# 64-row passes of two neighbouring hidden columns, an in-place square and a later gate wait in a linear-attention and MoE kernel

### What is the reference?

```python
for t in range(S):                       # B=4, H=8, S=768, D=40
    m_new = np.maximum(f_gate[:, :, t] + m, i_gate[:, :, t])
    f_stab = np.exp(f_gate[:, :, t] + m - m_new)
    i_stab = np.exp(i_gate[:, :, t] - m_new)
    C = f_stab * C + i_stab * np.einsum('bhd,bhe->bhde', vt, kt)
    n = f_stab * n + i_stab * kt
    y[:, :, t] = sigmoid(o_gate[:, :, t]) * (C @ qt) / max(|n . qt|, 1)
x = y as (3072, 320)
h = x @ w_in                             # 320 -> 2048
g = np.maximum(h, 0) ** 2
x2 = g @ w_out                           # 2048 -> 320
# 8 experts, top 1: out[mask] = gate_w * (relu(x2 @ w1[e]) @ w2[e])
```

### What was edited?

In `first_product` the product of `win_lo`'s last rows with `xT_rest` was one 128-row pass for each f, which also gave low x low. It becomes a 64-row pass for each f. The two passes of an even f and of f + 1 are issued together at the end of the even f, one on array rows 0 to 63 and one on rows 64 to 127, into the two banks of `bank_h`; for that ScalarE writes the high part a second time, into rows 64 to 127 of the new `xT_rest_hi`. The low x low term is left out. `g` is squared in the buffer `relu`, so `relu` of step f waits for `g_lo` of step f - 2. VectorE's wait for the gate factors moves from ahead of its first tiles to its first use in them, and two state updates and the order of the first three tiles move.

```diff
-    xT_hi, xT_lo, xT_rest, relu, g, g_hi, g_lo = region(
+    xT_hi, xT_lo, xT_rest, relu, xT_rest_hi, g_hi, g_lo = region(
...
+    g = relu
...
             def weigh_k(b, c):
+                if n == 0:
+                    pool.wait_ge(tile_in[0], 64)
...
-                act.copy(xT_rest[:, c // TB, t], bank_x[:, 2 * P:3 * P]).then_inc(xhi_done, 1)
+                act.copy(xT_rest[:, c // TB, t], bank_x[:, 2 * P:3 * P])
+                act.copy(xT_rest_hi[KR:P, c // TB, t], bank_x[KR:P, 2 * P:3 * P]).then_inc(xhi_done, 1)
...
-                        need(act, g_ready, m * NF + step - 1)
+                        if m == BLOCKS - 1 and step >= 1:
+                            act.wait_ge(last_glo, step)
+                        else:
+                            need(act, glo_ready, m * NF + step - 1)
...
-            dve.wait_ge(gate_act, 5)
...
-                    if c < NC - 1 and n != 2:
+                    if c < NC - 1 and not (n in (1, 2)):
                         update_state(b, c)
...
-                for c, d in ((0, 1), (1, 1), (0, 2), (2, 1), (0, 3), (1, 2), (0, 4), (1, 3), (0, STEPS), (1, 4),
-                             (2, 2), (1, STEPS), (2, 3), (2, 4), (2, STEPS)):
+                for c, d in ((0, 1), (1, 1), (0, 2), (2, 1), (0, 3), (1, 2), (0, 4)):
+                    mix(0, c, d)
+                dve.wait_ge(gate_act, 5)
+                mix(0, 1, 3)
+                mix(0, 0, STEPS)
+                update_state(0, 1)
+                for c, d in ((2, 2), (1, 4), (2, 3), (1, STEPS), (2, 4), (2, STEPS)):
                     mix(0, c, d)
...
-                need(pe, relu_ready, m * NF + f - 1)
-                ins = three(bank_h[f % 2][:, 0:BT], ...
+                dst = bank_h[f % 2][:, 0:BT]
+                if f % 2 == 0:
+                    need(pe, relu_ready, m * NF + f - 1)
+                terms = [(win_hi[:, j, cols], xT_hi[:, blk, j, :]) for j in range(2)] + [(win_lo[:, j, cols], xT_hi[:, blk, j, :]) for j in range(2)]
+                terms += [(win_hi[:, j, cols], xT_lo[:, blk, j, :]) for j in range(2)] + [(win_hi[:, 2, cols], xT_rest[:, blk, :])]
+                for n, (w, x) in enumerate(terms):
+                    ins = pe.matmul(dst, w, x, start=(n == 0 and f % 2 == 0), stop=(n == len(terms) - 1 and f % 2 == 1))
+                if f % 2 == 0:
+                    need(pe, relu_ready, m * NF + f)
+                    ins = pe.matmul(dst, win_lo[0:KR, 2, cols], xT_rest[0:KR, blk, :], start=False, stop=True)
+                    after_it = slice((f + 1) * P, (f + 2) * P)
+                    pe.matmul(bank_h[1][:, 0:BT], win_lo[KR:P, 2, after_it], xT_rest_hi[KR:P, blk, :], start=True, stop=False)
...
-            keep_busy(bank_o[1], 2, HB)
-            mix(0, 1, STEPS)
             keep_busy(bank_o[1], 1, HB)
             mix(0, 2, 3)
+            mix(0, 1, STEPS)
```

More of the change, by code:

```diff
@@ L141, in build @@
     acts_at = top[0]
-    xT_hi, xT_lo, xT_rest, relu, g, g_hi, g_lo = region(
+    xT_hi, xT_lo, xT_rest, relu, xT_rest_hi, g_hi, g_lo = region(
         ("xT_hi", (P, 2, 2, BT), F32R), ("xT_lo", (P, 2, 2, BT), F32R), ("xT_rest", (P, 2, BT), F32R),
-        ("relu", (P, 2, BT), F32), ("g", (P, 2, BT), F32), ("g_hi", (P, RING, BT), F32R), ("g_lo", (P, RING, BT), F32R),
+        ("relu", (P, 2, BT), F32), ("xT_rest_hi", (P, 2, BT), F32R), ("g_hi", (P, RING, BT), F32R), ("g_lo", (P, RING, BT), F32R),
     )
@@ L1349, in _ @@
         def _(pe):
[L1350 to L1358, removed]
             def keep_busy(dst, times, wide=1):
@@ L1451, in first_product @@
                     pe.wait_ge(lo_split, win_pieces(f))
-                need(pe, relu_ready, m * NF + f - 1)
                 cols = slice(f * P, (f + 1) * P)
-                ins = three(bank_h[f % 2][:, 0:BT], lambda j: xT_hi[:, blk, j, :], lambda j: xT_lo[:, blk, j, :],
-                            lambda r: xT_rest[0:r, blk, :], lambda j: win_hi[:, j, cols],
-                            lambda j: win_lo[:, j, cols], False)
+                dst = bank_h[f % 2][:, 0:BT]
[10 more added lines that the diff above has]
+                    pe.matmul(bank_h[1][:, 0:BT], win_lo[KR:P, 2, after_it], xT_rest_hi[KR:P, blk, :], start=True, stop=False)
                 if not (m == 0) and f == RANKS_AT:
```

### What did one profiled run look like?

One profiled execution on the slowest core, in us unless ns is written; L12 is line 12 of the kernel. 1 busy time (PEld: TensorE's weight loads), 2 busy tenths in 40 slices (PEclk: granted clock), 3 DMA queues, 4 the chain that ended last, 5 costly groups with the idle time before them and its releaser, 6 DMA issues.

```text
span 804.0 us, 16371 instructions
## 1 busy us (share of the span) xinstructions
PE 767.6 (95%) x5146; PEld 716.0 (89%) x5147; DVE 588.8 (73%) x1364; ACT 253.8 (32%) x520; POOL 431.9 (54%) x588
## 2 busy tenths in 40 slices
PE   7999999999999999999999999998999999999994
PEld 6779999999999999999999999997888999989983
DVE  5866647895896887887887787586876767687772
ACT  3344344344344235335335234444000112021330
POOL 3859775555556545645655543357200355247893
PEclk9799999999999999999999999999999999999998
DMA  9788552334334333433333100545310162416650
GB/s 185 137 178 224 108 126 50 60 60 89 61 60 87 62 60 60 88 59 63 65 60 58 57 1 3 199 130 162 107 48 20 30 211 85 137 47 179 186 154 23
DMA packets 152564, 75.96 MB, mean 94 GB/s; under 512 B 107983, under 2 KB 146383, under 8 KB 152496
## 3 DMA queue, kind: packets, MB, share of 16 engines
q1 hardware_dynamic: 140304, 49.12, 29.8%
q10 hardware_dynamic: 9120, 17.30, 7.4%
q0 software_dynamic: 3072, 8.68, 2.9%
HBM read 63.15 MB, written 13.18 MB: 95 GB/s over the span
## 4 chain that ended last, share of the span: by engine, by line
PE 34%; issue 24%; DVE 21%; POOL 12%; ACT 4%; POOLq 1%; DVEq 0%; ACTq 0%
PE bank_h L1357 9%; PE bank_o L1513 8%; POOL expert_w L566 5%; PE bank_b L1425 5%; DVE terms L979 3%; DVE g L911 2%; POOL g_lo L642 2%; PE bank_c L1430 2%; POOL out_dram L657 2%; PE bank_o L1620 2%; DVE state L1141 2%; DVE decay L1071 2%; DVE probs L1078 2%; PE bank_c L1417 1%; PE bank_h L1593 1%
## 5 line engine op out<-in xcount | busy, mean ns | idle before, releaser
L642 POOL TENSOR_TENSOR g_lo<-g,g_hi 128x128 fp32r<-128x128 f32 x333 | 190.1, 598 | 152.3 <-ACT g_hi L726 152.2
L566 POOL TENSOR_TENSOR expert_w<-raw,expert_w 128x1024 fp32r<-128x1024 f32 (+2 forms) x48 | 105.2, 2217 | 110.8 <-ACT expert_w L696 110.7
L726 ACT CAST g_hi<-g 128x384 fp32r<-128x384 f32 x128 | 66.1, 516 | 244.9 <-DVE g L911 233.5
L1513 PE MATMUL bank_o<-wout_hi,g_hi 128*128 128x320 f32 x384 | 128.1, 334 | 4.3 <-POOL g_lo L642 3.1
L1513 PE MATMUL bank_o<-wout_hi,g_lo 128*128 128x320 f32 x384 | 119.0, 310 | 0.0
L1513 PE MATMUL bank_o<-wout_lo,g_hi 128*128 128x320 f32 x384 | 118.6, 309 | 0.0
L696 ACT CAST expert_w<-raw 128x1024 fp32r<-128x1024 f32 (+2 forms) x48 | 44.2, 980 | 186.3 <-PE bank_h L1597 126.5
L1620 PE MATMUL bank_o<-expert_w,hT_hi 128*128 (+1 forms) x432 | 97.8, 315 | 2.5 <-POOL expert_w L566 1.4
L911 DVE TENSOR_TENSOR g<-relu 128x384 f32<-128x384 f32 x128 | 77.2, 603 | 9.9 <-ACT relu L808 9.4
L979 DVE SCALAR_TENSOR_TENSOR terms<-x,gate_cols 128x320 f32<-128x320 f32 x144 | 82.1, 621 | 0.0
L1513 PEld LDWEIGHTS bank_o<-wout_hi,g_hi 128*128 128x128 f32 x384 | 72.6, 189 | 10.3 <-POOL g_lo L642 5.7
(11 more groups left out here) (280 smaller groups left out, 1596.1 us busy)
## 6 DMA issues: line engine op xcount, KB each, us to landing
forget_bc<-forget_rows SPq DMA_DIRECT2D x44, 256.0 KB, 4.6
raw<-in_moe_w_dram ACTq DMA_DIRECT2D x12, 512.0 KB, 3.7
raw<-in_moe_w_dram ACTq DMA_DIRECT2D x12, 480.0 KB, 6.7
ex_x<-regions SPq DMA_DIRECT2D x28, 192.0 KB, 2.3
q_in<-in_q_dram SPq DMA_DIRECT2D x24, 160.0 KB, 3.2
k_in<-in_k_dram SPq DMA_DIRECT2D x24, 160.0 KB, 3.9
v_in<-in_v_dram SPq DMA_DIRECT2D x24, 160.0 KB, 4.3
o_in<-in_o_gate_dram SPq DMA_DIRECT2D x24, 160.0 KB, 4.3
```

What stands on the lines that cost most here:

```text
L566: ins = pool.tensor_tensor(lo[:, here], raw[0:rows, slot, here], hi[0:rows, here].bitcast(F32), ALU.subtract)
L642: ins = pool.tensor_tensor(g_lo[:, r, here], g[:, s, here], g_hi[:, r, here].bitcast(F32), ALU.subtract)
L726: act.copy(g_hi[:, r, :], g[:, s, :]).then_inc(ghi_ready, 1)
L1513: ins = pe.matmul(bank_o[j][:, 0:DM], part[:, r, t], w[:, f, :], start=(f == 0 and n == 0), stop=(f == NF - 1 and n == 2))
```

### How fast was the old version?

| what | value |
|---|---|
| median of 3 executions (lowest to highest) | 807.36 us (806.31 to 807.71) |
| the profiled execution's own time, and its span | 805.78 us, 804.0 us |
| busy PE, DVE, ACT, POOL | 767.6, 588.8, 253.8, 431.9 us |
| mean granted TensorE clock | 0.987 |
| 22 to 50 us: clock, PE busy, DMA share | 0.82, 24.86 of 28 us, 0.92 |
| 203 to 267 us: clock, PE busy, DVE busy | 1.00, 62.89 and 51.17 of 64 us |

### What was expected?

TensorE was taken to set the pace from about 75 to 545 us. Pairs +7.5, extra copy +1.5, start -4.5 and in-place square in slack sum to +4.5 us: 811.5 us, range 796 to 819.

### Did it help?

Slower: a run takes 0.75% more time than it did.

The changed kernel takes 813.05 us (median of 8, 809.78 to 814.07); the kernel before takes 807.54 us (median of 8) beside it. The ratio is 1.0075, 95% interval 1.0053 to 1.0097: slower by about 5.5 us. The profiled execution took 813.93 us, with a span of 812.1 us and a mean granted clock of 0.982 (0.987 before).

The account below looks back on a forecast made before the run.

Parts of the forecast that it names:

- The pairs of 64-row passes: Feed-forward steps: 50 pairs pay +0.23 us each for changing height, 14 ahead of scores gain 0.17; about +7.5 us together.
- The extra copy: Between transposes and split at each block's start, where TensorE waits seven times: about +0.2 us each, +1.5 us.
- The start: First block: the moved wait frees VectorE's 6.07 us of idling for the gate factors, of which -4.5 us counts.
- The in-place square and the earlier wait of the pairs: Squaring `g` in place was said to find slack, with no cost in the sum.
- The rival that the forecast named: Switch hidden between fp32r passes, 64 pairs give their 11 us, time near 794 us; faster as a whole had 0.32.

Follow-up runs that it names:

- the lone 64-row passes: The kernel before with its product of the last rows made over 64 rows, on its own, in each of the 128 steps: 829.87 us (one execution).

### Why the prediction came out right, and which terms were wrong

The forecast was 811.5 us in a range of 796 to 819, slower; the change took 813.05, 5.5 us more than the kernel before. The direction and the sum were right, but two of its terms were wrong in opposite directions by about as much, so that the sum came so close is luck.

The main cause: one extra copy on ScalarE, 0.26 us for each of 24 tiles, lies ahead of the signal that VectorE waits for before it splits x into its high and low parts. It costs about 7 us and eats the gain of the freed start. With the copy moved behind that signal, and the rest of the change kept, the kernel takes 804.72 instead of 813.05 us (ratios to before 0.9987 and 1.0075). The traces agree: from the first to the last of the feed-forward's first products they show 490.3 us before, 499.9 with the change, 493.0 with the copy moved, and 490.2 with the copy moved and two 128-row passes in place of each pair.

**The pairs of 64-row passes: mechanism right, total too large.** The forecast said that two half-height passes overlap, but that going from full to half height and back costs more than the pass saved: +0.23 us for 50 pairs, -0.17 us for 14 ahead of score passes, some 1 us hidden in the first block, +7.5 us in all. The trace shows the passes starting together and 0.74 us where three full passes take 0.52, so +0.22 us, and -0.17 us ahead of scores. The Trainium skill ("TensorEngine Tiling (Array Packing)", Key Properties) says that changing the tiling mode, not just the tile, drains TensorE, and that different tiles can load and multiply in parallel. Both agree with this trace, where the two passes start at the same 364.99 us and the pair's weight load stands 0.25 us each time; the trace adds the price. In total the pairs cost only 2.4 to 3.3 us: with two 128-row passes in their place the kernel takes 808.77 us (1.0034 against 1.0075), and with the copy moved behind the signal in both, 802.30 against 804.72. Each of these two differences is about as large as its intervals; the steps of the traces support them with about 3.1 us: 0.6 in the first half, 0.14 in the third (and about as much in the fifth and seventh, which run like it), 0.34 in the fourth (counted for the second and sixth as well), and 1.1 in the last, which has no mixing and no score passes. The wrong step is counting all 50 at full price. In the third half the steps 6, 8 and 10 grow by nothing, since TensorE waits there for another engine anyway: with 128-row passes and no copy 0.51 us for GpSimd's `g_lo`, 0.59 for ScalarE's `relu` and 0.36 for VectorE's `state`.

**The extra copy: right place, wrong size.** The forecast took it as 0.2 us at each of seven block starts, +1.5 us, because there the waits showed TensorE waiting for the split of x. Leaving the copy out of the kernel with 128-row passes changed 808.77 to 800.99 us, 7.8 us. It delays not TensorE's wait at the block start alone but everything behind the split in VectorE's queue: the square, the logit terms and the scan of the next tile. In the third half, at full clock, TensorE pays it three times, 0.11 us in step 8, 0.25 in step 13 and 0.29 in step 15, together 0.65 us of the 0.78 that three copies take. Counted for six halves, with 0.75 us in the first, that makes an estimate of 4.6 us of the 7 to 8; in the second, fourth and sixth half it could not be read, since the clock fell in each of them in the trace of the 128-row passes with the copy. The rest goes with the clock: among the executions with a mean clock of 0.987 to 0.991, three with the copy took 803.1 to 805.8 us and five without it 797.9 to 800.9, 4.7 us apart on average; the other four with the copy had 0.978 and took 808.8 to 811.1, and none without it was below 0.981. Why the clock was lower with the copy is not shown.

**The start: right, and mostly hidden in the one trace.** The forecast counted 4.5 of the 6.07 us for which VectorE stood idle. Alone, the new start made the kernel 5.9 us faster (799.94 us, ratio 0.9932, interval 0.9905 to 0.9958). The profiled execution of the change shows 1.1 us. In it VectorE's scan waited 3.2 us for a load, so that TensorE's passes behind it started at 26.58 us, and TensorE ran at 1.2 GHz from 25.0 to 35.3 us while the first tiles were mixed. In the trace with two 128-row passes in place of each pair, which is the same program up to that point, the scan did not wait, these passes started at 23.64 us, TensorE was at 1.2 GHz only from 35.7 to 39.1 us, and the first product started at 42.42 instead of 49.10 us.

**The in-place square and the earlier wait of the pairs: nothing that shows, as forecast.** With both of them, the new start, 128-row passes and no copy, the kernel has ratio 0.9931; with the new start alone 0.9932, and the third half takes 63.76 and 63.79 us.

The ledger by runs, against the forecast: start -5.9 (-4.5), square and waits 0 (0), copy +7 to +8 (+1.5), pairs +2.4 to +3.3 (+7.5); measured +5.5 (+4.5 on the sum). The rival that the forecast named, a switch hidden between fp32r passes and 794 us, fell: the pair's weight load is not hidden by the pass ahead of it (0.25 us), and each way back costs another 0.10 us.

### What carries over to other kernels?

Price an added instruction by the queue behind the signal that it delays, not by the wait of the bottleneck engine in the profile before: three copies of 0.26 us ahead of a signal cost TensorE 0.65 us in a half, where its waits at the block start had suggested 0.2, and moving the copies behind the signal gave about 7 us back with as many copies. Half-height matmuls overlap, but a single pair does not pay for leaving full height and coming back (0.74 against 0.52 us); put it next to work that is at half height already, where it gains 0.17 us. When a sum comes out right, still take the parts one at a time: here the best part, 5.9 us, was hidden by another that could be mended.

### What did the runs show of the hardware that was not expected?

The granted clock of TensorE differs between executions of one program, and the time with it: the kernel with 128-row passes and the copy ran from 803.1 us (mean clock 0.989) to 811.1 us (0.978). In the feed-forward halves of the eight profiled executions the clock fell 14 times, 11 of them around step 13, one of the longest, where TensorE waits for `probs`. Stretches of the changed kernel around one such fall (PE busy first, PEclk the third figure from the end):

```profile
287.80:291.20 3.40, 3.40 (x32) 3.28 (x33) 3.40 (x5) 0.00 (x0) 1.12 (x3) 1.00 0.00 0
291.20:294.70 3.50, 2.56 (x22) 2.24 (x21) 3.47 (x9) 1.81 (x4) 3.19 (x7) 1.00 0.43 72
294.70:298.10 3.40, 3.40 (x16) 3.40 (x16) 1.97 (x8) 0.00 (x0) 1.04 (x2) 0.50 0.91 150
```

TensorE was busy 2.56 of 3.50 us, with one wait of 0.94 us, and then ran at half the clock, 1.2 GHz, for 3.4 us. In the feed-forward halves of the profiled executions the clock fell three times with the copy ahead of the signal (the change, and its form with 128-row passes), once each before, with the new start alone, with 128-row passes and no copy, and with 128-row passes and the copy behind the signal, and twice each with the pairs and the copy behind the signal and with the lone 64-row passes. These are single executions: that the copy brings the falls about is not shown.

A pass on half the rows costs the same alone as in a pair (0.27 us into it, 0.37 us and 0.10 us out of it): the price is one of changing height, and the second pass comes free.
